# VectorE instead of GpSimd makes the low parts of w_out

**Profile.** One profiled execution on the slowest core, in us unless ns is written; L12 is line 12 of the kernel. 1 busy time (PEld: TensorE's weight loads), 2 busy tenths in 40 slices (PEclk: granted clock), 3 DMA queues, 4 the chain that ended last, 5 costly groups with the idle time before them and its releaser, 6 DMA issues. The chain is left out here.

```text
span 1052.1 us, 15652 instructions
## 1 busy us (share of the span) xinstructions
PE 1009.1 (96%) x5742; PEld 927.1 (88%) x5742; DVE 845.3 (80%) x1161; ACT 569.6 (54%) x1115; POOL 573.4 (54%) x468
## 2 busy tenths in 40 slices
PE   8999999979999999999999999999999999999998
PEld 7999999868888888888888888998879888788887
DVE  6888888877777977778977778888889888897783
ACT  6999999843334554435343444544364444644542
POOL 3677687685444555454755553665545745445330
PEclk9999999989999999999999999999999999999999
DMA  5454545331111121111111221122113122141211
GB/s 142 114 124 121 130 127 125 86 103 60 60 61 63 64 75 61 61 60 60 60 61 63 81 77 42 48 73 80 55 66 127 55 81 71 50 139 42 81 40 60
DMA packets 109484, 82.88 MB, mean 79 GB/s; under 512 B 61536, under 2 KB 92256, under 8 KB 109408
## 3 DMA queue, kind: packets, MB, share of 16 engines
q1 hardware_dynamic: 108352, 81.62, 26.1%
q10 hardware_dynamic: 1056, 0.26, 0.1%
HBM read 72.35 MB, written 4.79 MB: 73 GB/s over the span
## 5 line engine op out<-in xcount | busy, mean ns | idle before, releaser
L954 PE MATMUL ps_h<-xs_hi,Wh 128*128 128x384 f32 x1680 | 437.7, 341 | 31.1 <-DVE kept L1406 18.8
L954 PEld LDWEIGHTS ps_h<-xs_hi,Wh 128*128 128x128 f32 x1680 | 303.5, 189 | 65.6 <-DVE kept L1406 19.6
L636 POOL TENSOR_TENSOR Wo<-raw,Wo 128x1024 fp32r<-128x1024 f32 x42 | 103.6, 2468 | 334.3 <-ACT Wo L1159 334.3
L994 PE MATMUL ps_y<-Wo,u_hi 128*128 128x512 f32 x576 | 180.9, 395 | 0.0
L954 PE MATMUL ps_h<-xs_lo_t,Wh 128*128 128x384 f32 x480 | 162.7, 339 | 0.0
L978 PE MATMUL ps_y<-u_hi,Wo 128*128 128x512 f32 (+1 forms) x576 | 143.8, 336 | 2.5 <-DVE u_lo L1618 2.5
L1441 DVE TENSOR_TENSOR Wh<-raw,Wh 128x512 fp32r<-128x512 f32 x118 | 141.2, 1236 | 1.0 <-ACT Wh L1167 1.0
L1212 ACT ACTIVATE X<-X 128x768 f32<-128x768 f32 x84 | 70.9, 844 | 110.6 <-DVE X L1421 86.3
L954 PE MATMUL ps_h<-xs_lo_b,Wh 128*128 128x384 f32 x360 | 121.2, 337 | 0.0
L1186 ACT ACTIVATE kept<-ps_h 128x384 f32<-128x384 f32 x60 | 29.0, 484 | 166.4 <-PE ps_h L954 166.4
L1224 ACT ACTIVATE u_hi<-X 128x768 fp32r<-128x768 f32 x84 | 71.1, 847 | 86.3 <-DVE X L1612 44.7
(11 more groups left out here) (102 smaller groups left out, 2058.6 us busy)
## 6 DMA issues: line engine op xcount, KB each, us to landing
raw<-in_moe_w_out SPq DMA_DIRECT2D x42, 512.0 KB, 4.3
raw<-in_moe_w_in SPq DMA_DIRECT2D x24, 512.0 KB, 4.8
raw<-in_moe_w_gate SPq DMA_DIRECT2D x18, 512.0 KB, 3.6
raw<-in_moe_w_val SPq DMA_DIRECT2D x18, 512.0 KB, 3.7
o_sum<-o_both SPq DMA_DIRECT2D x32, 144.0 KB, 2.5
rcp_cols<-rcp_rows SPq DMA_DIRECT2D x32, 144.0 KB, 3.3
k_nat<-in_k SPq DMA_DIRECT2D x32, 128.0 KB, 2.6
v_nat<-in_v SPq DMA_DIRECT2D x32, 128.0 KB, 2.8
```

What stands on the lines that cost most here:

```text
L636: gp.tensor_tensor(slot[:, 1, :, :], raw_of(u), slot[:, 0, :, :].bitcast(FP32), ALU.subtract)\
L954: last = pe.matmul(bank(m, b), slot[:, part, w, kt, :], moving, start=first and kt == 0 and j == 0, stop=kt == 1 and j == 2, skip_group_ch ...
L994: last = pe.matmul(ps_y[:, t * BANK:(t + 1) * BANK], u[r % 2][:, f, toks], slot[:, part, f, :], start=first_in_chunk(r) and f == 1 and j == 0,
```

**Starting point.**

| | before |
|---|---|
| median of three runs | 1052.6 us |
| profiled execution, its own time | 1053.88 us |
| span of its records | 1052.1 us |
| granted TensorE clock, mean | 0.992 of full |
| TensorE matmul busy | 1009.1 us (96%) |
| VectorE busy | 845.3 us (80%) |
| GpSimd busy | 573.4 us (54%) |
| ScalarE busy | 569.6 us (54%) |

**Computes.**

```python
x = attention(q, k, v)                      # (2304, 512)
g = x @ w_gate                              # 512 -> 1536
val = x @ w_val
x = (g * (1.0 / (1.0 + np.exp(-g))) * val) @ w_out       # 1536 -> 512
h = x @ w_in                                # 512 -> 2048
g = np.where(h > 0.0, h, np.exp(np.minimum(h, 0.0)) - 1.0)
return g @ w2_out                           # 2048 -> 512
```

**Change tried.**

`out_lo` moves from the program of GpSimd to that of VectorE. It is the same subtraction on the same operands, 42 times, with the same wait for the high part and the same semaphore afterwards. On GpSimd it stood at the end of each pair's work, behind the sums for the next pair and ahead of the last sums of activations. On VectorE the one of pair r - 1 stands in pair r: in layer 1 between the sums `take_c21` and `take_c12` of the gate matrix, in layer 2 behind the first `u_to_lo`. The first stands at the end of pair 0, the last in the tail.

```diff
--- before.py
+++ after.py
@@ -630,12 +630,6 @@
                 if i == 2:
                     split.then_inc(w_split, 1)
 
-            def out_lo(r):
-                slot, u = Wo[r % 2], unit_at["out", r]
-                gp.wait_ge(w_hi_done, u + 1)
-                gp.tensor_tensor(slot[:, 1, :, :], raw_of(u), slot[:, 0, :, :].bitcast(FP32), ALU.subtract)\
-                    .then_inc(wo_split, 1)
-
             def first_weights(n):
 
                 if n == 1:
@@ -788,13 +782,11 @@
                     for m in matrices(r + 1) if r > 0 else ():
                         sums(unit_at["hidden", m])
                     next_x(r)
-                    out_lo(r)
                     next_x_lo(r)
                 else:
                     if r + 1 < FPAIRS:
                         sums(unit_at["hidden", matrices(r + 1)[0]])
                     next_x(r)
-                    out_lo(r)
                     next_x_lo(r)
 
         @block.tensor
@@ -1443,6 +1435,14 @@
                 if i == 2:
                     split.then_inc(w_split, 1)
 
+            def out_lo(r):
+                if r < 0:
+                    return
+                slot, u = Wo[r % 2], unit_at["out", r]
+                dve.wait_ge(w_hi_done, u + 1)
+                dve.tensor_tensor(slot[:, 1, :, :], raw_of(u), slot[:, 0, :, :].bitcast(FP32), ALU.subtract)\
+                    .then_inc(wo_split, 1)
+
             def turn_rcp(n):
                 if not here(n):
                     return
@@ -1524,6 +1524,8 @@
                     for i in range(3):
                         lo_part(value, i)
                 take_c21(gate)
+                if r > 1:
+                    out_lo(r - 1)
                 take_c12(gate)
                 if r == 0:
 
@@ -1553,6 +1555,8 @@
                 take_c12(value)
                 if len(new) > 1 and not ends:
                     lo_part(new[1], 2)
+                if r == 0:
+                    out_lo(0)
 
             def activated(r, f):
                 if r < PAIRS1:
@@ -1629,6 +1634,7 @@
                 pair2(r)
             activated(FPAIRS - 1, 1)
             activated(FPAIRS - 1, 0)
+            out_lo(FPAIRS - 1)
             u_to_lo(FPAIRS - 1, 1)
             u_to_lo(FPAIRS - 1, 0)
             for t in range(1, TT, 2):
```

**Predicted.** The prediction took TensorE to bound both layers. From 1052.6 us it took 18 us of returned layer-1 waits and added 2 us lost at chunk ends and in the tail: about 1036.5 us, range 1030 to 1047.

**Outcome.** Faster: a run takes 3.1% less time than it did.

The changed kernel takes 1019.98 us, the median of four runs (1017.21 to 1021.22); the kernel before took 1052.45 us beside it (1051.15 to 1054.13). The ratio is 0.9687 (95% interval 0.9663 to 0.9711): 32.5 us, or 3.1%, faster.

A forecast was written before the change was run, and what follows sets the result against it.

The forecast's parts named there:

- At most 43 us of idle time can come back: Both layers: TensorE is busy 1009.1 of 1052.1 us, so only some 43 us of its idle time is recoverable.
- 16 of 18.8 us for the first sum and 2 of 3.1 us for `take_c12`: TensorE's waits for two VectorE sums, the first in nearly every layer-1 pair: some 16 and 2 us come back.
- the chain then has about 2.2 us less against a wait of 1.1: Layer-1 VectorE chain, low parts to first sum: about 2.2 us shorter, against TensorE waits of about 1.1 us.
- In layer 2 TensorE hardly waits, so VectorE's relief gives nothing: Layer 2: TensorE hardly waits there, so relieving VectorE was to gain nothing.
- The operation fits a gap of 1.56 us in layer 1 and costs nothing: Layer 1, VectorE before `take_c12`: the added operation, sized like a 1.22 us low part, fits a 1.56 us wait, costing nothing.
- 2 us lost at chunk ends and in the tail: Chunk-end pairs with more VectorE work, and the tail with 1.2 us ahead of the last u_lo: 2 us lost.
- The way to slower: `out_lo` stretches to about 3 us, delaying `take_c12` and w_out loads: 1061 us; chance of slower by over 0.2%: 0.07.

**Why the prediction was right in direction and wrong in size.**

The forecast was 1036.5 us, with 1030 to 1047 as the range; measured were 1019.98, so 32.5 us came back where 16 were forecast. The main cause of the gain is what was forecast; the step that failed is the size of two terms, of the waits in layer 1 (18 us forecast, 27.3 measured) and of layer 2 (nothing forecast, 6.2 measured). GpSimd's subtraction of 128 x 1024 elements stalled VectorE's low parts of the next matrix (3.19 us for two that take 1.02 to 1.05 alone), and behind it the weight sums stretched VectorE's two products (2.90 instead of 1.82 us); both lay on the chain to a sum for which TensorE waited in nearly every layer-1 pair. It is shown, not only argued: with GpSimd computing the low parts as well, at their old place, and VectorE still computing them at the new one, the kernel took 1055.61 us. The stall is the larger part. With the weight sums held back alone the kernel took 1023.14 us, and a pair of layer 1 lost 0.27 us; with the stall alone and early sums it took 1039.61 us, and a pair lost 0.97; both together take 1.62.

Point by point:

- "At most 43 us of idle time can come back": a wrong bound in kind. Of the 36.7 us between the two profiled executions 14.2 came out of TensorE's *busy* time. The matmuls are the same, but the record of a matmul behind a wait is longer, and so are those at half clock, where a matmul of an output product follows the one before it after 0.43 us and not after 0.23.
- "16 of 18.8 us for the first sum and 2 of 3.1 us for `take_c12`": mis-sized, and this is the largest step. The list of TensorE's waits says about 1.1 us per pair; by the starts of the same matmuls in both traces a pair lost 1.62 us. The wait for the first sum cost 1.22 us plus 0.10 at the next matmul, and `take_c12` held up the second product of the next matrix by 0.17 plus 0.11 us, which the list counts in 4 pairs only. In place of 18 us, layer 1 from its second pair on gave 27.3. The step "the chain then has about 2.2 us less against a wait of 1.1" was right in kind: the chain to the first sum became 2.6 us shorter, which ended the loss of 1.62 us and left TensorE a margin of 1.16 us.
- "In layer 2 TensorE hardly waits, so VectorE's relief gives nothing": wrong. Layer 2 gave 6.2 us: 3.3 at each of two chunk ends, less 0.5 in the tail. The list of waits had them, as waits of up to 2.6 us for ScalarE, but ScalarE itself waited for VectorE, whose low part GpSimd stretched to 2.97 us. The shorter wait saved 1.5 us each time, and the absence of the stretch at half clock that had followed the longer one some 1.6 us more. With the change in layer 1 alone the kernel took 1025.31 us, and both waits of 2.6 us and both stretches were there.
- "The operation fits a gap of 1.56 us in layer 1 and costs nothing": right that it costs nothing, but it does not fit the gap. It took 1.89 us in a pair where GpSimd's activation sum ran beside it; the sum behind it ended at 444.87 us, and TensorE reached the product that needs this sum only at 446.06.
- "2 us lost at chunk ends and in the tail": too much. The tail lost 0.5 us, where TensorE waits for the last low parts of the hidden values, and chunk ends were won on: in layer 1 the pair behind one gained 0.7 us, in layer 2 a chunk end gained 3.3.
- The way to slower (`out_lo` pushes `take_c12` late and frees the buffer late, so that loads come late) did not arise: with the release left late and GpSimd's operation put back a pair took 24.74 us, the same as before, and in the changed kernel 23.12.

**What to carry to other kernels.**

An elementwise operation on GpSimd is not free because GpSimd is idle: look for VectorE operations beside it whose time is a multiple of that of their like, and price its collision, not its own duration. A stall counts only beyond the margin to the consumer, so two stalls on one chain cost more together (1.62 us per pair here) than the sum of what each costs alone (0.27 and 0.97). Size a wait by the starts of successive matmuls with and without it, not by the wait list alone, and look at the granted clock behind the longest waits.

**What the runs showed of the hardware.**

Moving 42 operations onto VectorE made it less busy by 33.5 us: the operation took 2.40 us on GpSimd (the median of 42) and 1.22 on VectorE where GpSimd was idle, and its absence from GpSimd shortened other operations of VectorE by more. In the changed kernel:

```profile
734.25 1.22 DVE L1443 TENSOR_TENSOR Wo<-raw,Wo 128x1024 fp32r<-128x1024 f32 x1
```

"GPSIMD Engine Reference" in the Trainium skill gives a ratio of 1.96 for a `tensor_tensor` addition of 2048 float32 elements (section 3.1); 2.40 to 1.22 is 1.97, for a subtraction of 1024 elements per partition.

Not all VectorE operations stalled. With GpSimd computing too, a sum that reads PSUM and SBUF took 0.56 us wholly inside GpSimd's 2.40 us (448.03 in 447.86 to 450.26), as long as it takes elsewhere, while the low parts behind it, with both inputs in SBUF, took 3.19 instead of 1.02. The stall goes both ways: the weight sum of a sum and a raw block (`w_sum<-w_sum,raw`) took 1.72 us on GpSimd beside VectorE's work with two inputs in SBUF, and 0.75 in the changed kernel. "SBUF — State Buffer" in the Trainium skill says that the two engines share a pair of ports under an exclusive lock, taken for whole instructions by GpSimd or by a VectorE operation with two SBUF inputs (section "SBUF: two separate sides"). The trace agrees: the sum with one input in SBUF kept its 0.56 us, and the low parts with two went from 1.02 to 3.19.

TensorE's clock fell to half for 3.4 us behind both 2.6-us waits of layer 2 in each of the three traces that had them (the kernel before, the one in which both engines compute the low parts, the one with the change in layer 1 alone), and behind neither of the 1.1-us waits at the same places in the changed kernel. In the middle of layer 1 none of the waits of 1.1 to 1.6 us was followed by it.
